# Attention front of a fused attention and two-layer MoE kernel: scores one tile ahead of the transposes instead of three, each engine's order written out

**Profile.** The page is one execution under the profiler, slowest core; times in us unless marked ns, Lnnn a source line. Parts: engine busy times, 40 slices in busy tenths (PEclk is TensorE's granted clock), DMA queues, the critical chain, the costliest instruction groups (busy, mean ns, idle before and its releaser), DMA issues.

```text
span 544.0 us, 8989 instructions
## 1 busy us (share of the span) xinstructions
PE 517.7 (95%) x3420; PEld 435.4 (80%) x3420; DVE 278.4 (51%) x535; ACT 223.0 (41%) x374; POOL 183.0 (34%) x207
## 2 busy tenths in 40 slices
PE   7979999999999999999999999789999999899992
PEld 7868888888888778888878887778998878788881
DVE  4987674444233432234555546335445477757850
ACT  2554555443232122233434335024746266756620
POOL 4774442000000011000001200204667488989941
PEclk9899999999999999999999999899999999999997
DMA  8886241597000001002223423246856378766100
GB/s 280 250 264 197 98 139 76 182 312 204 1 0 2 0 11 68 1 0 77 78 78 101 171 78 117 79 131 204 329 198 206 110 304 277 267 240 214 42 25 32
DMA packets 25835, 74.01 MB, mean 136 GB/s; under 512 B 5039, under 2 KB 5039, under 8 KB 25776
## 3 DMA queue, kind: packets, MB, share of 16 engines
q1 hardware_dynamic: 21504, 66.58, 37.2%
q0 software_dynamic: 3840, 6.32, 3.2%
q10 hardware_dynamic: 432, 0.33, 0.2%
HBM read 60.58 MB, written 18.91 MB: 146 GB/s over the span
## 4 chain that ended last, share of the span: by engine, by line
PE 82%; DVE 5%; POOL 4%; issue 4%; DMA 3%; ACT 1%; SPq 0%; POOLq 0%; DVEq 0%; ACTq 0%
PE bank L1079 11%; PE bank L1081 10%; PE bank L1080 10%; PE bank L1125 8%; PE bank L1127 8%; PE bank L1126 8%; PE bank L1092 4%; PE bank L1306 3%; PE bank L1307 3%; PE bank L1308 3%; PE bank L1037 2%; PE bank L1071 2%; PE bank L1304 2%; PE bank L1094 2%; POOL w_lo L318 2%
## 5 line engine op out<-in xcount | busy, mean ns | idle before, releaser
L318 POOL TENSOR_TENSOR w_lo<-raw,w_hi 128x256 fp32r<-128x256 f32 x100 | 85.6, 893 | 43.3 <-ACT w_hi L302 43.3
L473 POOL DMA_INDIRECT dispatched_rows<-rows,slot_idx x12 | 11.9, 994 | 248.1 <-DVE slot_idx L864 133.6
L302 ACT ACTIVATE w_hi<-raw 128x1024 fp32r<-128x1024 f32 x80 | 82.8, 1052 | 3.2 <-DMA raw<-dense_units 3.1
L549 ACT ACTIVATE g<-bank 128x512 f32<-128x512 f32 x48 | 28.8, 600 | 134.0 <-PE bank L1081 134.0
L765 DVE SCALAR_TENSOR_TENSOR g<-g,bank 128x512 f32<-128x512 f32 x48 | 33.0, 687 | 97.4 <-ACT g L549 97.4
L1079 PE MATMUL bank<-x_hi,w_hi 128*128 128x512 f32 x192 | 77.5, 403 | 0.9 <-DVE x_lo L758 0.9
L1125 PE MATMUL bank<-w_hi,g_hi 128*128 128x512 f32 x192 | 77.0, 401 | 0.0
L1127 PE MATMUL bank<-w_hi,g_lo 128*128 128x512 f32 x192 | 75.9, 395 | 0.0
L1126 PE MATMUL bank<-w_lo,g_hi 128*128 128x512 f32 x192 | 75.8, 395 | 0.0
L1081 PE MATMUL bank<-x_hi,w_lo 128*128 128x512 f32 x192 | 75.6, 394 | 0.0
L1080 PE MATMUL bank<-x_lo,w_hi 128*128 128x512 f32 x192 | 75.5, 393 | 0.0
(11 more groups left out here) (118 smaller groups left out, 934.7 us busy)
## 6 DMA issues: line engine op xcount, KB each, us to landing
raw<-expert_units SPq DMA_DIRECT2D x64, 512.0 KB, 4.9
raw<-dense_units SPq DMA_DIRECT2D x16, 512.0 KB, 5.4
tile_in<-attention_tiles SPq DMA_DIRECT2D x12, 592.0 KB, 6.7
dispatched_rows<-empty SPq DMA_DIRECT2D x24, 257.0 KB, 12.3
slot_rows<-dispatched_rows SPq DMA_DIRECT2D x24, 257.0 KB, 3.8
tile_in<-attention_tiles SPq DMA_DIRECT2D x12, 384.0 KB, 3.9
out<-rows,e_token POOLq DMA_INDIRECT x24, 4.9
mask<-masks ACTq DMA_DIRECT2D x1, 288.0 KB, 4.8
```

The lines of the kernel that those rows point to most:

```text
L302: act.activation(w_hi[u % RING][:, :], raw[u % RING][:, :], ACT.Copy).then_inc(s_whi, 1)
L318: last = engine.tensor_tensor(w_lo[u % RING][:, part], raw[u % RING][:, part], w_hi[u % RING][:, part].bitcast(F32), ALU.subtract)
```

**Timings so far.**

| what | value |
|---|---|
| time, median of 3 (lowest to highest) | 545.09 us (544.92 to 545.4) |
| profiled execution: time, span | 545.76 us, 544.0 us |
| PE busy | 517.7 us (95%) |
| VectorE (DVE) busy | 278.4 us (51%) |
| ScalarE (ACT) busy | 223.0 us (41%) |
| GpSimd (POOL) busy | 183.0 us (34%) |
| mean granted TensorE clock | 0.988 of full speed |
| chain that ended last: PE, DVE, POOL, issue, DMA | 82%, 5%, 4%, 4%, 3% |

**Computes.**

```python
# attention: 2 batches, 8 heads, 768 tokens, head size 64, 8 memory keys
for c in range(nc):                                   # chunks of 32 queries
    k_full = concat(mem_k, k[:, :, l_start:r_end])    # 16 keys to the left, 8 to the right
    v_full = concat(mem_v, v[:, :, l_start:r_end])
    a = exp(scale * q_c @ k_full.T - max)
    out[:, :, c_start:c_end] = (a / (a.sum() + 1e-09)) @ v_full
# dense layer: 1536 tokens, 512 -> 2048 -> 512
h = x @ w_in
x = (h * (1 / (1 + exp(-1.702 * h)))) @ w_out
# 8 experts, top 1, capacity 384: 512 -> 1024 -> 512
out[i] = gate_w[i] * (relu(x[i] @ w1[e]) @ w2[e])     # for the tokens kept
```

**Modification.** Scores run one tile ahead. Six tiles of scores stand before `dense_hidden(0)` instead of eight, and the two others move into later steps. In the front (tiles 0 to 3) the order on each engine is written out call by call. From tile 4 on, ScalarE runs `exps(t + 1)` between the two copies of tile t, VectorE runs `mask_max(t + 1)` and `inverse(t + 1)` in step t, and GpSimd normalises tile t before it subtracts the maximum of tile t + 1. The loads are issued in another order, and the mask is loaded in two transfers.

```diff
     EARLY = 10
     DENSE_FROM = TB
     SPLIT_AFTER = 3
-    LOAD_AFTER = 6
     AHEAD = 2
     ALONE = NT - DENSE_FROM
     SLT = CAP // P
...
         s_qk = [sem(f"s_qk{i}") for i in range(NSLOT)]
         s_v = [sem(f"s_v{i}") for i in range(NSLOT)]
         s_mask_in = sem("s_mask_in")
+        s_mask_rest = sem("s_mask_rest")
         s_const_in = sem("s_const_in")
         s_raw = [sem(f"s_raw{i}") for i in range(RING)]
         s_empty = sem("s_empty")
...
             last.then_inc(low_done(u)[0], 1)
 
 
-        split_in_slot = {SPLIT_AFTER + u: u for u in range(EARLY)}
         split_in_step = {u - AHEAD: u for u in range(EARLY, U0)}
-        assert max(split_in_slot) == NT and min(split_in_step) == ALONE
+        assert NT - SPLIT_AFTER + 1 == EARLY and min(split_in_step) == ALONE and DENSE_FROM == 4
         lead = STEPS - FT + 2
         split_in_step.update({lead + m: U0 + m for m in range(LAST_LEAD)})
 
...
                     sp.dma_start(slot_rows[:, j, 0:ROW], scratch[(SLT * e + j) * P:(SLT * e + j + 1) * P, :])\
                       .then_inc(s_slot_in[j], 16)
 
-            for t in range(NSLOT):
+            for t in range(DENSE_FROM):
                 load_queries(t)
             load_values(0)
-            unit = 0
-            for t in range(NSLOT, NT + NSLOT):
-                if t < NT:
-                    load_queries(t)
-                if t - NSLOT + 1 < NT:
-                    load_values(t - NSLOT + 1)
-                if t >= LOAD_AFTER and unit < EARLY:
-                    load_unit(unit)
-                    unit += 1
+            load_values(1)
+            load_queries(DENSE_FROM)
+            load_values(2)
+            load_unit(0)
+            load_values(3)
+            for t in range(DENSE_FROM, NT):
+                if t + 1 < NT:
+                    load_queries(t + 1)
+                load_values(t)
+                load_unit(t - SPLIT_AFTER)
+            unit = NT - SPLIT_AFTER
             while unit < U0:
                 load_unit(unit)
                 unit += 1
...
                     pool.tensor_tensor(part, part, by_row(prob_inv[t % 2], x0, x1), ALU.mult).then_inc(s_norm, 1)
 
             less_max(0)
-            for t in range(NT):
+            for t in range(DENSE_FROM - 1):
+                less_max(t + 1)
+                normalise(t)
+            for t in range(DENSE_FROM - 1, NT):
+                normalise(t)
                 if t + 1 < NT:
                     less_max(t + 1)
-                normalise(t)
             pool.wait_ge(s_fill, 16 * (SLOTS // P))
             for b in range(NBLK):
                 if b == NBLK - 1:
...
 
         @block.scalar
         def _(act):
-            act.dma_start(mask[:, :, :], mask_in).then_inc(s_mask_in, 16)
+            act.dma_start(mask[:, 0:1, :], mask_in[:, 0:1, :]).then_inc(s_mask_in, 16)
+            act.dma_start(mask[:, 1:3, :], mask_in[:, 1:3, :]).then_inc(s_mask_rest, 16)
             act.dma_start(w_gate[:, :, :], w_gate_in).then_inc(s_const_in, 16)
             act.dma_start(const[:, :], const_in).then_inc(s_const_in, 16)
 
...
                     act.activation(prob[t % 2][:, x0:x1, :], masked[t % 2][:, x0:x1, :], ACT.Exp, scale=SCALE)\
                        .then_inc(s_exp, 1)
 
-            def copy_pT(t):
-                if t >= 2:
+            def copy_pT(t, g):
+                x0, x1 = GROUPS[g]
+                if t >= 2 and g == 0:
                     act.wait_ge(s_pv, t - 1)
-                for g, (x0, x1) in enumerate(GROUPS):
-                    act.wait_ge(s_pT, NG * t + g + 1)
-                    act.activation(probT[t % 2][0:KEYS, x0:x1, :],
-                                   pT_bank(t, g)[0:KEYS, :].rearrange("p (x q) -> p x q", x=BPG), ACT.Copy)\
-                       .then_inc(s_pTa, 1)
+                act.wait_ge(s_pT, NG * t + g + 1)
+                act.activation(probT[t % 2][0:KEYS, x0:x1, :],
+                               pT_bank(t, g)[0:KEYS, :].rearrange("p (x q) -> p x q", x=BPG), ACT.Copy)\
+                   .then_inc(s_pTa, 1)
 
             def x_high(t):
                 act.wait_ge(s_pv, t + 1)
...
                     act.wait_ge(s_Y, i - 1)
                 act.activation(g_hi[i % 2][:, :], g32[i % 2][:, :], ACT.Copy).then_inc(s_ghi, 1)
 
-            for t in range(-2, NT + 1):
-                i = t - DENSE_FROM
-                if i < 0:
-                    if t >= 0:
-                        copy_pT(t)
-                    if t >= 1:
-                        x_high(t - 1)
+            exps(0)
+            exps(1)
+            for t in range(DENSE_FROM):
+                copy_pT(t, 0)
+                copy_pT(t, 1)
+                if t < 2:
                     exps(t + 2)
-                    if t in split_in_slot:
-                        split_hi(act, split_in_slot[t])
-                    continue
-                x_high(t - 1)
-                split_hi(act, split_in_slot[t])
-                if t < NT:
-                    tanh(i)
-                    copy_pT(t)
-                    g_high(i)
-                if t + 2 < NT:
-                    exps(t + 2)
+                elif t == DENSE_FROM - 2:
+                    split_hi(act, 0)
+                x_high(t)
+            exps(DENSE_FROM)
+            for t in range(DENSE_FROM, NT):
+                if t > DENSE_FROM:
+                    x_high(t - 1)
+                split_hi(act, t - SPLIT_AFTER)
+                tanh(t - DENSE_FROM)
+                copy_pT(t, 0)
+                if t + 1 < NT:
+                    exps(t + 1)
+                copy_pT(t, 1)
+                g_high(t - DENSE_FROM)
+            x_high(NT - 1)
+            split_hi(act, NT - SPLIT_AFTER)
 
             def copy_rows(b):
                 if b == 0:
...
             def mask_max(t):
                 place = t % TPB
                 which = 0 if place == 0 else 2 if place == TPB - 1 else 1
-                if t == 0:
-                    dve.wait_ge(s_mask_in, 16)
+                if t < 2:
+                    dve.wait_ge((s_mask_in, s_mask_rest)[t], 16)
                 if t >= 2:
                     dve.wait_ge(s_exp, NG * (t - 1))
 
...
                 dve.tensor_tensor(g_lo[i % 2][:, :], g32[i % 2][:, :], g_hi[i % 2][:, :].bitcast(F32),
                                   ALU.subtract).then_inc(s_glo, 1)
 
-            for t in range(-3, NT + 1):
-                i = t - DENSE_FROM
-                if i < 0:
-                    if t + 1 >= 0:
-                        inverse(t + 1)
-                    mask_max(t + 3)
-                    if t >= 1:
-                        x_low(t - 1)
-                    if t in split_in_slot:
-                        split_lo(dve, split_in_slot[t])
-                    continue
-                x_low(t - 1)
+            mask_max(0)
+            mask_max(1)
+            inverse(0)
+            mask_max(2)
+            inverse(1)
+            mask_max(3)
+            x_low(0)
+            inverse(2)
+            inverse(3)
+            x_low(1)
+            split_lo(dve, 0)
+            x_low(2)
+            mask_max(DENSE_FROM)
+            x_low(3)
+            inverse(DENSE_FROM)
+            for t in range(DENSE_FROM, NT):
+                if t > DENSE_FROM:
+                    x_low(t - 1)
+                if t + 1 < NT:
+                    mask_max(t + 1)
+                split_lo(dve, t - SPLIT_AFTER)
+                gated(t - DENSE_FROM)
                 if t + 1 < NT:
                     inverse(t + 1)
-                if t + 3 < NT:
-                    mask_max(t + 3)
-                split_lo(dve, split_in_slot[t])
-                if t < NT:
-                    gated(i)
-                    g_low(i)
+                g_low(t - DENSE_FROM)
+            x_low(NT - 1)
+            split_lo(dve, NT - SPLIT_AFTER)
 
             def copy_rows(b):
                 if b == 0:
...
                 scores(t)
             keep_warm(WARM_SECOND)
             pe.wait_ge(s_pool_c, 4)
-            for t in range(NT):
+            scores(3)
+            for t in range(DENSE_FROM):
+                transposes(t, 0)
+                transposes(t, 1)
+                values(t)
+                if t == 1:
+                    scores(DENSE_FROM)
+            for t in range(DENSE_FROM, NT):
                 i = t - DENSE_FROM
-                if i < 0:
-                    transposes(t, 0)
+                if t + 1 < NT:
+                    scores(t + 1)
+                dense_hidden(i)
+                transposes(t, 0)
+                if i:
+                    dense_outputs(i - 1, lambda: transposes(t, 1))
+                else:
                     transposes(t, 1)
-                    scores(t + 3)
-                else:
-                    if t + 3 < NT:
-                        scores(t + 3)
-                    dense_hidden(i)
-                    transposes(t, 0)
-                    if i:
-                        dense_outputs(i - 1, lambda: transposes(t, 1))
```

(2 more changed lines are left out.)

**Effect.** The edit cost 0.78% of the run time.

The changed kernel is slower. Its median is 551.31 us (547.59 to 553.89, 21 runs), that of the kernel before in the same sessions 546.64 us (544.56 to 550.88, 21 runs). The ratio is 1.0078 with a 95% interval of 1.0058 to 1.0098, so about 0.0078 x 546.64 = 4.3 us are lost (3.2 to 5.4 us by the interval; the two medians differ by 4.7 us). Single runs of either kernel differ by 6 us, so the ratios carry the verdicts here and the traces carry the places.

What follows compares the result with a forecast made beforehand. VectorE paces the front, then PE bounds: its idle time before tile 4's value product counts. Dense start 4.5 us earlier, 2.94 us of scores moved later, value product 1.3 us past break-even: 546.4 us, range 543.6 to 549.0.

Steps and rivals of the forecast that it cites:

- Direction, and the place: Tile 4's value product misses its 36.5 us break-even start; chances 0.48 slower, 0.26 within 0.2%, 0.26 faster.
- the 4.5 us by which the dense layer starts earlier: Front: with maxima of tiles 5 and 6 and a sum off VectorE's path, dense start at about 29.2 us.
- The chain through tile 5: From the end of tile 4's maximum (about 28.4 us) through tile 5's exponentials to tile 4's second copy: 9.4 us, ending 37.8 us.
- The step that failed: the clock: TensorE behind the idle stretch before tile 4's value product: a fall of the granted clock would add time; no size given.
- the forecast's 1.3 us: Value product of tile 4 starts at 37.8 us, 1.3 us later than the 36.5 us needed to break even.

**Why the prediction was right in direction and too low.**

**The cause.** The change loses about 4.3 us (ratio 1.0078) in one place, the step of tile 4, where no dense output products stand on TensorE yet to cover a wait. There the product of the probabilities with the values waits 2.62 us for a copy that ScalarE now makes behind the exponentials of tile 5, and behind this step TensorE's granted clock falls to 0.50, its lower level of 1.2 GHz. In the trace of the changed kernel the step is 3.00 us longer (8.69 us instead of 5.69 us) and the work behind it takes 2.58 us more (7.98 us instead of 5.40 us). With the two copies put ahead of the exponentials, nothing else changed, the ratio was 1.0023 (0.9996 to 1.0050). With the order left as changed and 40 unused products run in the wait, the clock held and the ratio was 1.0031 (1.0008 to 1.0054). With the copies first and the waits that remain filled, it was 0.9994 (0.9969 to 1.0020). The traces agree with these ratios: the first row transposes of the dense layer, before which both kernels have done the same useful products, started at 161.6 us before the change, and in these three runs 1.1 us later, 1.8 us later and 0.3 us earlier, where the ratios say 1.3 us later, 1.7 us later and 0.3 us earlier.

**Direction, and the place: right.** The prediction said that of the 4.5 us by which the dense layer starts earlier 2.94 us go to the two tiles of scores that move behind its start, and that the order of exponentials and copy then costs more than is left. In the run with the copies first and the remaining waits filled the dense layer started at 29.29 us instead of 33.72 us (4.43 us won); 2.94 us went to the two tiles of scores and 1.16 us to the stretch from there to the value product of tile 4, 6.85 us instead of 5.69 us. (Its first transposes now wait for GpSimd's product of tile 4, 0.97 us where nothing is filled in; before the change they did not.) That leaves 0.3 us, and the first row transposes show 0.3 us.

**The chain through tile 5: right in size.** The prediction put the work from the maximum of tile 4, through the exponentials of tile 5, to the value product of tile 4 at 9.4 us; in the trace of the changed kernel it runs from 30.32 to 39.66 us, 9.34 us. From the dense start (29.2 us) to the value product (37.8 us) that made 8.6 us; measured were 8.69 us in the changed kernel and 8.70 us with the wait filled. Three runs with the same front order showed the dense start at 29.16, 29.29 and 29.63 us; the profiled changed kernel itself had 30.97 us, in an execution whose scores of tile 3 began over 1 us later than theirs.

**The step that failed: the clock, named but left out of the sum.** "A fall of the granted clock behind that idle stretch would add to it", the prediction said, and added nothing. The clock fell in the changed kernel, and the products behind the wait took 7.98 us instead of 5.40 us. With this 2.6 us the loss comes to 1.3 + 2.6 = 3.9 us, near the 4.3 us measured and inside its interval (3.2 to 5.4 us); the forecast's 1.3 us is outside it. So 546.4 us was too low, and 551.31 us lies above the range (543.6 to 549.0 us). Not all of that gap is the change: the kernel before took 546.64 us beside the changed kernel and 545.09 us in the three runs that the forecast started from, which is 1.55 of the 4.9 us. The trace of the kernel before had the price. Behind an idle time of 1.61 us the clock was 0.75 from 13.5 to 20.2 us, and a tile of scores took 2.45 us instead of 1.54 us:

```profile
13.88 1.34 PE L1052 MATMUL bank<-ident,prob 128*96 128x128 f32 x8 [1.61 <-POOL prob L458]
15.14 2.45 PE L1037 MATMUL bank<-tile_in 64*64 64x96 f32 x32
```

```profile
13.50:20.20 6.70, 6.24 (x80) 5.43 (x80) 6.00 (x10) 2.38 (x5) 5.18 (x8) 0.75 0.71 209
```

The page "TensorE: Matmul & The Clock Gate" of the Trainium skill says in "Part 1: The HAM clock gate" that "the default state is throttled, and activity releases the throttle". The trace agrees: 0.50 behind the sparse step, 1.00 behind the same step with unused products in it.

**What the wait alone did not explain.** The wait of 2.62 us isn't the only way to the fall: with the copies first, and so without it, the clock still fell to 0.59, and with the scores of tile 3 moved back behind the first transposes as well to 0.50. In these two runs no single wait between the first dense product and the value product was over 0.97 us, and TensorE was busy for 4.27 of 6.85 and of 6.84 us. Before the change it was busy for 4.08 of 5.69 us there, and the clock held. What decides between the two outcomes stays open, and each trace is one execution: whether the clock falls in all of them isn't shown.

**What the order of the front's scores did not do.** The profiled changed kernel waited 2.35 us ahead of the scores of tile 3, and the first transposes stood behind it. With these scores put back behind the transposes the ratio was 1.0095 (1.0065 to 1.0125) for 1.0078; with the copies first it was 1.0038 (1.0012 to 1.0064) for 1.0023. That order is not the cause. Left open is what share the new order of the transfers has in the dense start: it was not run by itself.

**What to carry to other kernels.**

Where an engine runs in program order, a call that was moved forward for the next tile is paid for by whatever stands behind it: look for the step of the pipeline that has nothing to cover it, here the first one beside the dense layer, and follow its wait there. Work moved from one side of a saturated stage to the other is no gain; only idle time of the bounding engine before it counts. A sparse stretch ahead of saturated TensorE work had two prices here, the idle time and the slow products behind it: put both into the sum, and test the second by itself with unused products in the wait.

**What the runs showed of the hardware.**

With the copies first and the scores of tile 3 back behind the first transposes, the granted clock fell to 0.50 behind a step in which TensorE never waited longer than 0.96 us at once. That cost 3.0 us (8.40 us instead of 5.40 us), more than the step's three waits together (2.56 us). Two runs with the same step, busy 4.27 us in it, differed: with the copies alone put first the clock was 0.59 (1.57 us lost), in this one 0.50.

In the changed kernel GpSimd's subtraction took 1.61 us for tile 4, and 2.52 us for tile 5, beside which VectorE split a weight unit. The page "GPSIMD Engine Reference" of the Trainium skill, section "1. Specifications", has GpSimd share its SBUF interfaces with VectorE where that has two inputs in SBUF, as the split has; the trace agrees, with 0.91 us for one such overlap.
